# One xLSTM attention stage: output gate by tanh, its per-head share on GpSimd, scores ahead of own outputs, fewer weight pieces during attention, and a shorter first scan

**Profile.** The page is one execution under the profiler, slowest core; times in us unless marked ns, Lnnn a source line. Parts: engine busy times, 40 slices in busy tenths (PEclk is TensorE's granted clock), DMA queues, the critical chain, the costliest instruction groups (busy, mean ns, idle before and its releaser), DMA issues.

```text
span 654.1 us, 10012 instructions
## 1 busy us (share of the span) xinstructions
PE 635.1 (97%) x3762; PEld 543.3 (83%) x3762; DVE 247.7 (38%) x381; ACT 162.5 (25%) x339; POOL 188.8 (29%) x189
## 2 busy tenths in 40 slices
PE   8987899999899999999999999999999999999997
PEld 4876777888688888888999898989989898998987
DVE  6589985333722242224232222312223131222222
ACT  3556643222322232223111111111111111111111
POOL 2567658628700000003840017700068000000000
PEclk7679999999799999999999999999999999999999
DMA  7466613202300000000320002300013000001011
GB/s 216 121 193 172 167 52 93 73 1 84 93 1 1 0 0 0 0 0 18 95 66 0 1 0 85 92 0 0 0 49 95 0 0 0 0 0 40 0 40 40
DMA packets 19896, 30.88 MB, mean 47 GB/s; under 512 B 3456, under 2 KB 12736, under 8 KB 19872
## 3 DMA queue, kind: packets, MB, share of 16 engines
q1 hardware_dynamic: 19728, 30.42, 15.9%
q10 hardware_dynamic: 144, 0.14, 0.1%
HBM read 28.43 MB, written 1.97 MB: 46 GB/s over the span
## 4 chain that ended last, share of the span: by engine, by line
PE 90%; DVE 7%; issue 1%; ACT 1%; DMA 0%; DVEq 0%; SPq 0%; ACTq 0%
PE bank L604 46%; PE bank L705 9%; PE bank L704 9%; PE bank L703 9%; PE bank L644 4%; PE bank L650 4%; PE bank L647 3%; DVE quo L933 2%; PE bank L476 2%; PE bank L521 1%; PE bank L464 1%; DVE quo L930 1%; DVE pr L890 1%; PE bank L507 1%; DVE qd L897 1%
## 5 line engine op out<-in xcount | busy, mean ns | idle before, releaser
L604 PE MATMUL bank<-xx,wab 128*128 (+1 forms) x960 | 236.5, 398 | 0.0
L604 PEld LDWEIGHTS bank<-xx,wab 128*128 128x128 f32 x960 | 180.2, 189 | 41.6 <-issue 0.2
L1009 DVE SCALAR_TENSOR_TENSOR act_l<-bank,act_h 128x512 fp32r<-128x512 f32 x96 | 66.3, 691 | 237.5 <-ACT act_h L820 237.5
L820 ACT ACTIVATE act_h<-bank 128x512 fp32r<-128x512 f32 x96 | 57.4, 598 | 283.3 <-PE bank L705 216.7
L320 POOL TENSOR_TENSOR wab<-raw,zeros 128x768 fp32r<-128x768 f32 (+2 forms) x32 | 40.3, 1260 | 190.8 <-PE bank L650 127.0
L604 PE MATMUL bank<-xx,ex 128*128 x384 | 92.7, 391 | 0.0
L604 PEld LDWEIGHTS bank<-xx,ex 128*128 128x128 f32 x384 | 70.9, 188 | 13.5
L969 DVE TENSOR_TENSOR prod<-prod,bank 128x512 f32<-128x512 f32 x36 | 24.7, 686 | 107.6 <-PE bank L604 107.6
L705 PE MATMUL bank<-ex,act_l 128*128 128x320 f32 x192 | 59.3, 309 | 0.0
L705 PE MATMUL bank<-wab,act_l 128*128 128x320 f32 x192 | 59.3, 309 | 0.0
L704 PE MATMUL bank<-ex,act_h 128*128 128x320 f32 x192 | 59.3, 309 | 0.0
(11 more groups left out here) (121 smaller groups left out, 685.7 us busy)
## 6 DMA issues: line engine op xcount, KB each, us to landing
raw<-w SPq DMA_DIRECT2D x16, 320.0 KB, 3.0
raw<-w SPq DMA_DIRECT2D x16, 256.0 KB, 2.6
nat_s<-nat SPq DMA_DIRECT2D x12, 324.0 KB, 4.9
qk_s<-qk SPq DMA_DIRECT2D x24, 160.0 KB
raw<-w SPq DMA_DIRECT2D x16, 128.0 KB, 2.7
tok<-o_gate SPq DMA_DIRECT2D x6, 320.0 KB, 5.3
raw<-w_out SPq DMA_DIRECT2D x6, 320.0 KB, 3.1
raw<-w_a SPq DMA_DIRECT2D x4, 384.0 KB, 3.3
```

The costliest lines, as they stand in the source:

```text
L604: last = nc.tensor.matmul(psum, a, b, start=start and i == 0, stop=stop and i == len(passes) - 1)
L820: nc.scalar.activation(act_h[:, f % 2, :], bank[f % 4][:, :], ACT.Relu).then_inc(hh_ready, 1)
L1009: nc.vector.scalar_tensor_tensor(act_l[:, f % 2, :], bank[f % 4][:, :], 0.0, act_h[:, f % 2, :].bitcast(F32), ALU.max, ALU.subtract).then_ ...
```

**Old kernel.**

- time, median of 3 runs: 655.27 us (655.24 to 655.54)
- the profiled execution's own time / its span: 655.85 us / 654.1 us
- TensorE busy over the span: 635.1 us (97%)
- VectorE, ScalarE, GpSimd busy over the span: 247.7, 162.5, 188.8 us
- first own outputs (step 0) / those of step 3 / of step 10 start at: 18.0 / 39.6 / 86.6 us
- first matmul of the MLP's second layer starts at: 101.2 us
- TensorE idle-free work of a step at full clock, by the chain of waits: exponents 0.86, carried outputs 1.00, own outputs 1.00, update 0.30, scores 1.12, query exponents 0.38, turning outputs 0.44: 5.1 us
- turning a finished block of x, in each of steps 7 to 10: 0.55 us
- ScalarE's work of a step: decays 2.17, copy of outputs 0.59, gate 0.47, query decays 0.17 + 0.58: 4.0 us
- GpSimd's work of a step: value weights 0.89, memory decay 0.59, copy 0.24, weight piece 1.47 + 1.81: 5.0 us
- VectorE's other work of a step: two products with decays 0.68 each, queries 0.68, memory 0.32, two small ones on 8 columns 0.16 each: 2.7 us

**Computes.**

```python
# attention, for every token t (k, v, q are rows of 40; C is 40 x 40 per head)
m_new = max(f_t + m, i_t)
f_stab, i_stab = exp(f_t + m - m_new), exp(i_t - m_new)
C = f_stab * C + i_stab * outer(v_t, k_t)
n = f_stab * n + i_stab * k_t
denom = max(abs(n . q_t), 1)
y_t = 1 / (1 + exp(-o_gate_t)) * (C q_t) / denom
# then, with x = y as 1536 x 320
x = ((x @ w_a) * (x @ w_b)) @ w_out              # d_ff 1536
out = sum_e p[:, e] * (relu(x @ w1[e]) @ w2[e])  # 4 experts, 1024 wide, p normalised
```

**Patch.** The output gate, `1 / (1 + exp(-o))`, becomes `(1 + tanh(o / 2)) / 2`. VectorE no longer forms and inverts `(1 + exp(-o)) * denom` on 128x320; it forms `(tanh + 1) * numerator` on 128x320 (one operand in PSUM) and inverts twice the denominator on 128x8. GpSimd multiplies the two (`gate_outputs`). TensorE issues the scores of the next step ahead of the own outputs, and half of the exponents one step earlier; it waits for the numerator's read, not for the finished row. GpSimd splits weight pieces in two of every three steps. The first scan is cut to 128 columns, with the other 640 after the first key terms; the gates come by two queues; two clears move to GpSimd; three filling matmuls go; the first key terms are copied by ScalarE; the first exponents contract over 128 rows, 112 of them zeros, where they had 16. ScalarE's query decays go ahead of its output copy, and VectorE's memory update behind the products.

```diff
-        e_c = sb("e_c", [2 * H, P], F32, attn)
+        e_c = sb("e_c", [P, P], F32, attn)
...
-            sp.dma_start(g_i[:, :], gates[0]).then_inc(gates_in, 16)
+            sp.dma_start(cst[:, :], consts).then_inc(consts_in, 16)
...
             load_queries(1)
+            load_values(1)
             sp.wait_ge(m_ready, 1)
             sp.dma_start(l_before[:, :], g_m[:, FIRST:S].rearrange("h (c t) -> h c t", t=P)).then_inc(late_m_in, 16)
             sp.dma_start(l_m[:, :], g_m[:, FIRST + 1:S + 1].rearrange("h (c t) -> h c t", t=P)).then_inc(late_m_in, 16)
-            load_values(1)
...
+            sp.wait_ge(cum_clear, 1)
...
-                load_mlp_piece(piece)
-                piece += 1
+                if n % 3 != 1:
+                    load_mlp_piece(piece)
+                    piece += 1
...
+            nc.gpsimd.memset(e_c[:, :], 0.0).then_inc(e_c_clear, 1)
             for slot in range(4):
                 nc.gpsimd.memset(qk_s[:, slot, 0, :, :], 0.0).then_inc(gaps_clear, 1)
+            nc.gpsimd.memset(cum3[:, :, :, :], 0.0).then_inc(cum_clear, 1)
...
-            def repeat_rest(n):
-
-                at = ((n % 2) * NC + n // 2) * XW
+            def gate_outputs(n):
+
+                b, at = n % 2, ((n % 2) * NC + n // 2) * XW
+                y = tok[:, at:at + DM].rearrange("p (h d) -> p h d", h=H)
+                pool.wait_ge(num_read, n + 1)
+                pool.wait_ge(den_ready, 3 * n + 3)
+                share = den[:, b, :].rearrange("p (h a) -> p h a", a=1).to_broadcast([P, H, D])
+                nc.gpsimd.tensor_tensor(y, quo[:, b, :].rearrange("p (h d) -> p h d", h=H), share, ALU.mult).then_inc(x_ready, 1)
                 pool.wait_ge(x_ready, n + 1)
                 nc.gpsimd.tensor_copy(tok[:, at + DM:at + XW], tok[:, at + 2 * P:at + DM]).then_inc(rest_twice, 1)
...
+            piece = 0
             for n in range(1, STEPS - 2):
                 if n >= FIRST_MEMORY:
                     decay_memory(n)
                 if n + 1 < STEPS - 2:
                     weigh_values(n + 1)
-                repeat_rest(n - 1)
-                mlp_piece(n - 1)
-            repeat_rest(STEPS - 3)
-            mlp_piece(STEPS - 3)
-            repeat_rest(STEPS - 2)
-            mlp_piece(STEPS - 2)
-            repeat_rest(STEPS - 1)
-            for i in range(STEPS - 1, NMLP):
+                gate_outputs(n - 1)
+                if n % 3 != 0:
+                    mlp_piece(piece)
+                    piece += 1
+            for n in range(STEPS - 3, STEPS):
+                gate_outputs(n)
+                mlp_piece(piece)
+                piece += 1
+            for i in range(piece, NMLP):
...
-                        pick, row = cst[0:2 * H, 2 * P + h:2 * P + h + 1].to_broadcast([2 * H, P]), e_c[:, :]
+                        pick, row = cst[:, 2 * P + h:2 * P + h + 1].to_broadcast([P, P]), e_c[:, :]
...
-                    pe.wait_ge(x_ready, n)
+                    pe.wait_ge(num_read, n)
                 else:
-                    pe.wait_ge(ucol_ready, 2)
+                    pe.wait_ge(ucol_ready, 1)
...
             def step(n):
                 more = n + 1 < STEPS
+                if 0 <= n - FIRST_TURN < TPB:
+                    turn_x(n - FIRST_TURN)
                 if more:
-                    exponents(n + 1, 0)
-                    if 0 <= n - FIRST_TURN < TPB:
-                        turn_x(n - FIRST_TURN)
                     exponents(n + 1, 1)
                     if n == EARLY:
                         turn_late_terms()
@@ -562,15 +572,22 @@
                     up_half(0, 0, 0)
                 if n >= FIRST_MEMORY:
                     carried_outputs(n)
-                own_outputs(n)
-                if n < STEPS - 2:
-                    update(n)
                 if more:
                     scores(n + 1)
                     if n + 1 >= FIRST_MEMORY:
                         query_exponents(n + 1)
+                own_outputs(n)
+                if n < STEPS - 2:
+                    update(n)
+                if n + 2 < STEPS:
+                    exponents(n + 2, 0)
                 if more:
                     turn_outputs(n)
+
+            def turn_early_terms(c):
+
+                pe.wait_ge(early_u, c + 1)
+                nc.tensor.transpose(ps_n[:, c * 2 * H:(c + 1) * 2 * H], e_u[:, c * P:(c + 1) * P], ident[0:2 * H, 0:2 * H]).then_inc(early_u_turned, 1)
...
-                    nc.tensor.matmul(ps_q[:, :], fill[:, 0:P], fill[:, :], start=True, stop=True)
+                    nc.tensor.matmul(ps_q[:, :], fill[:, :], fill[:, None, :].to_broadcast([P, PAIRS, P]), start=True, stop=True)
...
-                    pe.wait_ge(x_ready, STEPS)
+                    pe.wait_ge(num_read, STEPS)
...
-                        if j == 1:
-                            pe.wait_ge(x_ready, STEPS)
...
             warm_up(8)
             pe.wait_ge(const_ready, 2)
             exponents(0, 0)
+            turn_early_terms(0)
             exponents(0, 1)
-            for c in range(EARLY):
-                pe.wait_ge(early_u, c + 1)
-                nc.tensor.transpose(ps_n[:, c * 2 * H:(c + 1) * 2 * H], e_u[:, c * P:(c + 1) * P], ident[0:2 * H, 0:2 * H]).then_inc(early_u_turned, 1)
-                if c == 0:
-                    scores(0)
-                    warm_up(3)
+            scores(0)
+            exponents(1, 0)
+            pe.wait_ge(ucol_first, 1)
+            turn_early_terms(1)
             for n in range(STEPS):
                 step(n)
...
-            act.dma_start(cst[:, :], consts).then_inc(consts_in, 16)
+            act.dma_start(g_i[:, :], gates[0]).then_inc(gates_in, 16)
...
-                act.wait_ge(ucol_ready, 1 if n // 2 < EARLY else 2)
+                if n < 2:
+                    act.wait_ge(ucol_first, 1)
+                else:
+                    act.wait_ge(ucol_ready, 1 if n // 2 < EARLY else 2)
...
-            def exp_output_gates(n):
+            def output_gates(n):
...
-                nc.scalar.activation(o, o, ACT.Exp, scale=-1.0).then_inc(ogate_ready, 1)
+                nc.scalar.activation(o, o, ACT.Tanh, scale=0.5).then_inc(ogate_ready, 1)
...
+                if more and n + 1 >= FIRST_MEMORY:
+                    query_decays(n + 1)
                 act.wait_ge(ot_ready, n + 1)
                 nc.scalar.copy(ot[:, n % 2].rearrange("p a t -> p (a t)"), ps_ot[:, :]).then_inc(ot_copied, 1)
-                exp_output_gates(n)
-                if more and n + 1 >= FIRST_MEMORY:
-                    query_decays(n + 1)
+                output_gates(n)
 
             def x_hi(i):
 
@@ -784,6 +801,8 @@
                 at = slice(i % TPB * P, (i % TPB + 1) * P)
                 nc.scalar.copy(xx_tiles[:, i // TPB, 0, :, at], turned).then_inc(xh_ready, 1)
 
+            act.wait_ge(early_u_turned, 1)
+            nc.scalar.copy(ucol[:, 0:2 * H], ps_n[:, 0:2 * H]).then_inc(ucol_first, 1)
             decays(0, 0)
             decays(0, 1)
...
-            nc.vector.memset(cum3[:, :, :, :], 0.0).then_inc(gate_step, 1)
-            nc.vector.memset(e_c[:, 0:1], 0.0).then_inc(gate_step, 1)
...
-            dve.wait_ge(gate_step, 5)
+            dve.wait_ge(gate_step, 3)
+            dve.wait_ge(e_c_clear, 1)
             dve.wait_ge(gates_in, 32)
-            nc.vector.tensor_tensor_scan(g_m[:, 1:S + 1], g_f[:, :], g_i[:, :], NEG, ALU.add, ALU.max).then_inc(m_ready, 1)
-            dve.wait_ge(m_ready, 1)
+            then(nc.vector.tensor_tensor_scan(g_m[:, 1:P + 1], g_f[:, 0:P], g_i[:, 0:P], NEG, ALU.add, ALU.max))
             then(nc.vector.tensor_tensor(e_t[:, own(0)], g_f[:, own(0)], g_m[:, own(0)], ALU.add))
             then(nc.vector.tensor_tensor(e_t[:, own(0)], e_t[:, own(0)], g_m[:, after(0)], ALU.subtract))
-            nc.vector.tensor_tensor_scan(e_c[:, 1:P], ones[0:2 * H, 1:P], e_t[:, 1:P], 0.0, ALU.mult, ALU.add).then_inc(early_c, 1)
+            nc.vector.tensor_tensor_scan(e_c[0:2 * H, 1:P], ones[0:2 * H, 1:P], e_t[:, 1:P], 0.0, ALU.mult, ALU.add).then_inc(early_c, 1)
             then(nc.vector.tensor_tensor(e_u[:, own(0)], g_i[:, own(0)], g_m[:, after(0)], ALU.subtract))
             dve.wait_ge(early_c, 1)
-            nc.vector.tensor_tensor(e_u[:, own(0)], e_u[:, own(0)], e_c[:, :], ALU.subtract).then_inc(early_u, 1)
+            nc.vector.tensor_tensor(e_u[:, own(0)], e_u[:, own(0)], e_c[0:2 * H, :], ALU.subtract).then_inc(early_u, 1)
+            nc.vector.tensor_tensor_scan(g_m[:, P + 1:S + 1], g_f[:, P:S], g_i[:, P:S], g_m[:, P:P + 1], ALU.add, ALU.max).then_inc(m_ready, 1)
+            dve.wait_ge(m_ready, 1)
...
-            key_terms(0)
...
                 dve.wait_ge(num_ready, n + 1)
-                nc.vector.tensor_scalar(den[:, b, :], nq, -1.0, 1.0, ALU.mult, ALU.max).then_inc(den_ready, 1)
-                dve.wait_ge(den_ready, 4 * n + 1)
-                nc.vector.tensor_tensor(den[:, b, :], den[:, b, :], nq, ALU.max).then_inc(den_ready, 1)
```

(37 more changed lines are left out.)

**Predicted.** The prediction took VectorE to bound the kernel from about 45 us to the end of attention, TensorE afterwards. Savings of 8.6, 3.5, 3.3 and 0.5 us made together 16 us, giving 639 us, range 632 to 646.

**Effect.** Change in run time: -3.3%.

The kernel after takes 634.21 us (median of four, 631.59 to 635.21), the kernel before in the same comparison 655.25 us (655.11 to 655.54): a ratio of 0.9672, 95% interval 0.9642 to 0.9702, or 21 us less. The profiled execution took 635.21 us, with a span of 633.4 us against 654.1 us.

The account below looks back on a forecast made before the run.

Parts of the forecast that it names:

- step 1 to step 3: Early attention steps: removing the stall behind two gate chains, each with a reciprocal on the path, gives 3.5 us.
- step 3 to step 10: Seven attention steps between own outputs: 47.1 us before, 38.5 afterwards at 5.5 us a step, 8.6 saved.
- VectorE bounds the steps, and TensorE binds afterwards at about 5.5 us: Attention from about 45 us: VectorE falls to about 3.5 us a step, TensorE's 5.1 binds; 5.5 taken instead of 6.67.
- The term for a step that also turns a block of x, 5.65 us: Attention steps with a turned block: TensorE's work is 5.65 us instead of 5.1.
- GpSimd is close behind and may hold the memory decay back: Attention steps: GpSimd averages 5.0 us; two running steps with pieces could delay the memory decay, within 3 to 5 us lost.
- The launch saves 3.3 us, as TensorE runs there without a gap at half clock: Launch: scan cut from 1.75 to about 0.35 us, starting some 0.6 earlier, and 1.46 us of filler gone; 3.3 saved.
- the possibility that the clock stays up: TensorE's clock, 0.50 from 16 to 24 us, stays up as its early waits shrink: up to 6 us more.
- Three to five microseconds lost if the late cumulative sums come too late: Step 2: sums ready near 27 us are now wanted earlier and could stall TensorE, within 3 to 5 us lost.
- The ninth weight piece is split last and takes most of the end's gain: End of attention: shorter chain ahead of the second layer gives about 1.2 us; the late-split piece leaves 0.5.
- A slower kernel, at a chance of 0.03: Whole kernel: chance 0.03 that the change makes it slower, against 0.95 for faster and 0.02 for within 0.2%.

**Why the prediction was right in sum, and which step failed.**

**What made the kernel faster.** The main cause of the 21 us is the new gate, which takes the wide reciprocal out of VectorE's chain: with the gate alone put back on VectorE in its old form, all else as in the changed kernel, the kernel took 653.01 us instead of 634.21. The second cause is TensorE's clock in the launch: with the first exponents alone back on 16 rows the kernel took 637.65 us, and the MLP's second layer began 3.64 us later. Put in alone, the new gate brought the second layer of the old kernel forward by 9.2 us in the one trace (5.7 us in the median time), and the 128 rows by 4.8 us (6.4 us in the median time). The parts do not add up. The 18.8 us of the first comparison are more than the old gate chain itself: in the new order TensorE and VectorE then took turns in one loop of up to 7.2 us a step, and the granted clock fell in places (0.90 from 48 to 60 us).

By stretch of the program, the second layer being the end of what changed:

| stretch | before | after | saved | forecast |
|---|---|---|---|---|
| start to own outputs of step 1 | 25.10 | 17.00 | 8.10 | 3.3 |
| step 1 to step 3 | 14.38 | 10.93 | 3.45 | 3.5 |
| step 3 to step 10 | 47.08 | 37.90 | 9.18 | 8.6 |
| step 10 to the MLP's second layer | 14.65 | 14.62 | 0.03 | 0.5 |
| second layer to the end | 552.89 | 552.95 | -0.06 | 0 |
| sum | 654.1 | 633.4 | 20.7 | 16 |

**VectorE bounds the steps, and TensorE binds afterwards at about 5.5 us: right, with 5.27 us in a plain step.** VectorE had 11.72 of 12 us busy before; after, TensorE had 10.49 of 10.53. The term for a step that also turns a block of x, 5.65 us, measured 5.54.

**GpSimd is close behind and may hold the memory decay back: near, but no time was lost on TensorE.** GpSimd was busy 10.18 of 10.53 us. From 28 to 66 us VectorE waited 5.2 us in three places for the decayed memory, 2.8 us at the longest, but TensorE was busy for 37.96 of 38 us in that stretch. A step with a weight piece took GpSimd 5.7 us and one without 2.25 (forecast 6.1 and 2.8); the product in it took 0.72 us (forecast about 0.8). Whether dropping every third weight piece was needed has not been tried by itself. The new gate in the old kernel, with a piece in every step, had steps of 5.48 us in a loop that GpSimd was not part of; but GpSimd repeated every 5.68 us there, so with steps of 5.27 us it could have become the bound, at up to 0.4 us a step; this is an estimate from these numbers.

**The launch saves 3.3 us, as TensorE runs there without a gap at half clock: this step failed.** It priced the short scan (1.4 us, and 0.6 for an earlier start) and the filler (1.46 us), which add up to nearer 3.5, and kept the half clock as given. Of the 8.1 us, 4.2 are the clock (with 16 rows the own outputs of step 1 began at 21.20 instead of 17.00 us) and 1.1 the short scan (with the long scan they began at 18.13 us); the other 2.8 us, the filler matmuls and the new order among them, were not run alone. The forecast did name the possibility that the clock stays up, "because TensorE's early waits shrink", and gave it up to 6 us as an upside outside the sum. The size lies within that bound, and the reason is wrong. With the long scan back, and with it a wait of 1.21 us on TensorE, the clock stayed at 1.00; with no wait at all but 16 rows it fell to 0.50. The contraction over 112 rows of zeros, which looks like idle work in the diff and was not weighed in the forecast at all, did it.

**Three to five microseconds lost if the late cumulative sums come too late: did not happen.** The transfer of the sums was issued at 17.89 us instead of 23.42 us, since the launch had moved ahead too, and TensorE had 7.83 to 8.00 of every 8 us busy from 8 to 24 us. **The ninth weight piece is split last and takes most of the end's gain: right.** The gate chain ahead of the second layer is shorter, but the MLP waits for that piece, which GpSimd splits behind its share of the last gate, by the waits of the kernel after between 72 and 84 us:

```profile
PE bank L661 <- POOL wout L327: 1.7, 1, 1.7
```

Of the 0.5 us, 0.03 are left.

**A slower kernel, at a chance of 0.03: did not come about.** The tanh takes ScalarE 0.474 us where the exp took 0.473, and the whole execution has one table load of 1.28 us, as the kernel before has.

**Left open.** One open point is the worth of the scores ahead of the own outputs, taken by itself. With the old order put back on TensorE alone the kernel took 643.26 us, 9.0 us more, but through ScalarE's order, which had been changed to match. Comparing loops, the new gate in the old order ran 5.48 us a step and 6.39 with a turned block, the whole change 5.27 and 5.54; the seven steps differ by 4.1 us; how much of this is the order and how much the fewer weight pieces is argued from the chain, not shown. Why the new gate alone gave two groups of times, 643.7 and 650 to 651 us, is open too.

**What to carry to other kernels.**

Find the serial chain that blocks the next use of a buffer, and shrink the element count of its slow operation: a reciprocal of 8 columns at 0.19 us replaced one of 320 at 2.15 us, and without it all the rest of the change was worth 2.7 us. When TensorE shows half clock while it is busy without a gap, look at how many rows its matmuls use: padding a contraction from 16 to 128 rows with zeros made the first group of eight matmuls longer (1.54 us, against 1.15) and the next one not (1.05 us, against 1.15), and it brought the MLP forward by 3.6 us here. Orders on two engines that hand over to each other are one edit: changing one of them back alone gave a loop of 6.21 us a step, slower than the new gate in either full order (5.48 and 5.27 us).

**What the runs showed of the hardware.**

- The granted clock fell to 0.50 in a launch whose matmuls ran back to back but whose exponents fed 16 of 128 rows (a gap-free stretch from 5 us, fall between 8 and 9 us), and did not fall with 128 rows, mostly zeros, across an idle gap of 1.21 us. It fell in the launch of all three traces with 16 rows and of none of the five with 128. In the later steps of the kernel after, which mix matmuls over 40, 80 and 128 rows, it was 1.00 from 28 to 66 us.
- The 128 rows were mostly slower at the start and not later: the first group of eight took 1.54 us in the kernel after, 1.16 us in the one with the long scan, and the first two 2.07 and 1.62 us in the kernel before with 128 rows, against 1.15 us with 16 rows. In the kernel after the group at 6.80 us took 1.05 us, with 16 rows the one at 6.35 us took 1.15 us, both at a recorded clock of 1.00. With 16 rows a group took 2.07 us at 0.50; no trace has one with 128 rows at that clock.
- The record of the granted clock reads 1.00 in the first microseconds, but the eight filling matmuls of 512 columns took 3.59 us, 0.45 us each, where three of them later took 1.46 us at 0.50 and 0.82 us at 1.00; and in the kernel before with 128 rows the first group of exponents took 2.07 us at a recorded 1.00, though the same group with 16 rows took 1.15 us in the kernel before. At the very start the recorded clock does not tell how long a matmul took; why was not shown.
- VectorE's combination of two operands in SBUF (128x320) took from 0.49 to 2.11 us. The one begun at 30.40 us took 2.11 us and ended 0.35 us after GpSimd's subtraction (30.35 to 32.16 us); one begun at 58.21 us took 1.62 us and ended 0.35 us after another (57.67 to 59.48 us). All twelve of the kernel before fit: ten began while GpSimd split a weight piece and ended 0.34 to 0.36 us after that operation; the other two, begun with GpSimd idle (24.06 us) or within 0.04 us of the end of its operation (46.00 us), took 0.49 us. The new form, with one operand in PSUM, took 0.476 us on average although GpSimd was busy 10.18 of 10.53 us. So part of what the change won on VectorE, about 1.1 us a step from 48.86 to 68.86 us (1.62 less 0.49), was by these timings a wait for GpSimd, not work.
